# W1's split parts kept in DRAM and loaded straight into the bundles, blank pages written later, one operand's split moved from VectorE to GpSimd

**Trace summary.** How to read it: one execution, slowest core, us unless ns; L and a number is a source line. 1 busy time by engine, 2 the same in 40 slices (tenths; PEclk the granted TensorE clock), 3 DMA queues, 4 the chain that set the end, 5 groups by cost and what they waited for, 6 DMA issues and landing times. The chain is left out here.

```text
span 2069.2 us, 37024 instructions
## 1 busy us (share of the span) xinstructions
PE 1907.1 (92%) x12542; PEld 1777.4 (86%) x12542; DVE 1446.2 (70%) x2329; ACT 831.8 (40%) x1270; POOL 1421.1 (69%) x853
## 2 busy tenths in 40 slices
PE   9899989999997899889999989988899998999998
PEld 7788879888886898889998889888899998888897
DVE  4876665555655798977877779888887878533443
ACT  3433333323322554444544454544454544322321
POOL 5877767776784787768887989787878887311111
PEclk9999999999998999999999999999999999999999
DMA  9737666766664434333434333334344543511652
GB/s 236 191 122 218 193 196 193 211 199 204 193 199 147 118 97 134 96 118 109 125 94 120 99 116 104 111 107 122 112 133 127 156 126 100 187 41 41 227 185 93
DMA packets 240504, 295.02 MB, mean 143 GB/s; under 512 B 18750, under 2 KB 175166, under 8 KB 240256
## 3 DMA queue, kind: packets, MB, share of 16 engines
q1 hardware_dynamic: 235344, 277.92, 45.2%
q0 software_dynamic: 5040, 15.51, 2.3%
HBM read 211.67 MB, written 82.74 MB: 142 GB/s over the span
## 5 line engine op out<-in xcount | busy, mean ns | idle before, releaser
L787 POOL TENSOR_TENSOR BL<-stage,BH 128x1024 fp32r<-128x1024 f32 (+1 forms) x231 | 578.5, 2509 | 185.0 <-ACT BH L1035 184.7
L2210 PE MATMUL bank<-BH,OH 128*128 128x256 f32 x1344 | 394.7, 294 | 61.3 <-DVE acc L1734 55.4
L2212 PE MATMUL bank<-BL,OH 128*128 128x256 f32 x1344 | 389.0, 289 | 0.0
L2213 PE MATMUL bank<-BH,OL 128*128 128x256 f32 x1344 | 389.0, 289 | 0.0
L2210 PEld LDWEIGHTS bank<-BH,OH 128*128 128x128 f32 x1344 | 265.3, 197 | 78.0 <-DVE OL L1716 28.2
L1734 DVE SCALAR_TENSOR_TENSOR acc<-bank,Pw,acc 128x256 f32<-128x256 f32 x648 | 281.7, 474 | 64.5 <-PE bank L2213 63.3
L1035 ACT ACTIVATE BH<-stage 128x1024 fp32r<-128x1024 f32 (+1 forms) x231 | 237.0, 1026 | 194.0 <-DMA stage<-in_moe_w 150.1
L2213 PEld LDWEIGHTS bank<-BH,OL 128*128 128x128 f32 x1344 | 266.5, 198 | 0.0
L2212 PEld LDWEIGHTS bank<-BL,OH 128*128 128x128 f32 x1344 | 265.9, 198 | 0.0
L1716 DVE SCALAR_TENSOR_TENSOR OL<-V,OH 128x768 fp32r<-128x768 f32 x96 | 186.2, 1940 | 92.1 <-ACT OH L1052 92.1
L2183 PE MATMUL bank<-XHa,BH 128*128 128x384 f32 x640 | 219.4, 343 | 13.7 <-POOL BL L787 5.1
(11 more groups left out here) (260 smaller groups left out, 4506.5 us busy)
## 6 DMA issues: line engine op xcount, KB each, us to landing
sorted_rows<-blank SPq DMA_DIRECT2D x147, 257.0 KB, 3.9
stage<-sums SPq DMA_DIRECT2D x256, 128.0 KB, 2.4
stage<-sums SPq DMA_DIRECT2D x128, 256.0 KB, 3.3
stage<-in_moe_w SPq DMA_DIRECT2D x192, 128.0 KB, 2.5
stage<-in_moe_w SPq DMA_DIRECT2D x96, 256.0 KB, 3.0
w1raw<-in_moe_w SPq DMA_DIRECT2D x32, 512.0 KB, 5.9
w2raw<-in_moe_w SPq DMA_DIRECT2D x32, 512.0 KB, 5.0
sums<-Sf SPq DMA_DIRECT2D x32, 512.0 KB, 4.5
```

Source lines behind the costliest of these rows:

```text
L787: nc.gpsimd.tensor_tensor(BL[i][:, cols], stage[STAGES[s]][:, cols], BH[i][:, cols].bitcast(F32), ALU.subtract).then_inc(s_bl, 1)
L2210: mm(dst, OH[o][:, col, tok], BH[w][:, w2], start=(i < 2 and u == 0), stop=False, skip_group_check=True)
L2212: mm(dst, OH[o][:, col, tok], BL[w][:, w2], start=False, stop=False, skip_group_check=True)
L2213: last = mm(dst, OL[o][:, col, tok], BH[w][:, w2], start=False, stop=(u == 1), skip_group_check=True)
```

**Old kernel.**

| | value |
|---|---|
| median of three executions | 2066.75 us |
| the profiled execution, its own time | 2070.83 us |
| span of the profile | 2069.2 us |
| PE busy | 1907.1 us (92%) |
| DVE busy | 1446.2 us (70%) |
| POOL busy | 1421.1 us (69%) |
| ACT busy | 831.8 us (40%) |
| bytes moved by DMA | 295.02 MB, mean 143 GB/s |
| mean granted TensorE clock | 0.963 |

**Computes.**

```python
def reference(q, k, v, moe, moe2):                     # shortened
    ret = (q @ k.T / sqrt(64)) * decay_mask            # 4 batches, 8 heads, 576 positions
    x = merge_heads(ret @ v)                           # N x D = 2304 x 512

    P = exp(x @ w_gate - max)                          # dense mixture, E = 8 experts, F = 1024
    8 times: P /= P.sum(1) + 1e-9; P /= P.sum(0) + 1e-9; P *= N / E
    x = sum over e of P[:, e:e+1] * (relu(x @ w1[e]) @ w2[e])

    e = argmax(x @ w_gate2)                            # second mixture: one expert for a token
    out = softmax weight of e * (relu(x @ w1_2[e]) @ w2_2[e])
```

**Modification.**

- `sums1` gives way to `kept1`, which holds W1's seven blocks of each quarter, high and low part, written out of `W1H` and `W1L` in stage 1 in four transfers for each part. `W1H`/`W1L` of a step may be written again only when these have ended (`s_kept`).
- In stages 2 and 3 the W1 half of a bundle is loaded as high and low part straight into its tile (`load_w1_stage`), and `unit` waits for the transfer. ScalarE and GpSimd split only the W2 half (512 columns in place of 1024), and the stage buffers hold only that.
- In stage 1 only 24 blank pages are written; the other 123 are written from `blank2` in stages 2 and 3, five or six in a pair.
- In stage 1 the next step's W1 is asked for before the writes of this one.
- The low part of operand 1 moves from VectorE to GpSimd. Before it, ScalarE applies ReLU to `V22` in place.
- The loops of SP over the pairs are unrolled.

```diff
+        BW, BH, BL = [], [], []
+            t, a = place(f"BW{i}", [P, 2, 2 * D], F32R, at)
+            BH.append(t[:, 0, :])
+            BL.append(t[:, 1, :])
...
-        sums1 = nc.dram_tensor("sums1", [E, NQ, 4, P, NK * P], F32, kind="Internal").ap()
+        kept1 = nc.dram_tensor("kept1", [E, NQ, P, 2, NP, NK * P], F32, kind="Internal").ap()
...
+            def keep_w1(e, q, part):
+                k = step_no(0, e, q)
+                sp.wait_ge((s_w1h, s_w1l)[part], 3 * k + 3)
+                w, done = (W1H, W1L)[part][q % 2][:, :, :].bitcast(F32), s_kept[q % 2]
+                to = kept1[e, q][:, part, :, :]
+                for i in range(2):
+                    sp.dma_start(to[:, 3 * i, :].rearrange("p (a f) -> p a f", a=NK), w[:, i:4:2, :]).then_inc(done, 16)
+                sp.dma_start(to[:, 1:7, :].rearrange("p (g t) f -> p g t f", g=2)[:, :, 0:2, :],
+                             w[:, 6:14, :].rearrange("p (g t a) f -> p g t (a f)", g=2, t=2)).then_inc(done, 16)
+                sp.dma_start(to[:, 6, :], w[:, 4:6, :].rearrange("p a f -> p (a f)")).then_inc(done, 16)
...
             def load_ahead(e, q):
                 k = step_no(0, e, q)
-                keep_w1_sums(e, q)
-                if q in (1, 2):
+                if not (fixed(e, E - 1) and q == NQ - 1):
                     sp.wait_ge(s_w1l, 3 * k + 2)
...
+                keep_w1(e, q, 0)
+                keep_w1(e, q, 1)
...
+            def load_w1_stage(sb, e, h, s):
+                n = pair_no(sb, e, h)
...
+                elif s > 3:
+                    ready = (s_q[5], s_q[2], s_q[3])[s - 4], 2 * n + 1
+                elif fixed(n, 1):
+                    ready = s_q[(1, 6, 7, 4)[s]], 2
+                else:
+                    ready = s_q[(6, 7, 4, 1)[s]], 2 * n
+                sp.wait_ge(*ready)
+                w = buf(n, s)
+                if s == 3:
+                    for u in range(2):
+                        sp.dma_start(BW[w][:, :, u * NK * P:(u + 1) * NK * P].bitcast(F32),
+                                     kept1[e, 2 * h + u][:, :, 0 if u else NP - 1, :]).then_inc(s_w1b[w], 16)
+                else:
+                    u, at = s // 4, (0, 2, 4, 0, 1, 3, 5)[s]
+                    sp.dma_start(BW[w][:, :, 0:D].bitcast(F32).rearrange("p x (i f) -> p x i f", i=2),
+                                 kept1[e, 2 * h + u][:, :, at:at + 2, :]).then_inc(s_w1b[w], 16)
...
             def load_pair(sb, e, h, after=None):
+                n = pair_no(sb, e, h)
                 for s in range(SLOTS):
-                    load_stage(sb, e, h, s)
+                    if not fixed(n, LAST):
+                        load_w1_stage(sb, e, h, s)
+                    if not fixed(n, 0):
+                        load_w2_stage(sb, e, h, s)
                     if after and s in after:
                         after[s]()
+                    if n in PAGES and s < len(PAGES[n]):
+                        page(*PAGES[n][s])
...
             def bundle_lo(n, s):
-                i, cols = buf(n, s), columns(n)
-                pool.wait_ge(s_bh, SLOTS * n + s + 1)
-                nc.gpsimd.tensor_tensor(BL[i][:, cols], stage[STAGES[s]][:, cols], BH[i][:, cols].bitcast(F32),
-                                        ALU.subtract).then_inc(s_bl, 1)
+                i = buf(n, s)
+                pool.wait_ge(s_bh, SLOTS * (n - 1) + s + 1)
+                nc.gpsimd.tensor_tensor(BL[i][:, D:2 * D], stage[STAGES[s]][:, :, :].rearrange("p r f -> p (r f)"),
+                                        BH[i][:, D:2 * D].bitcast(F32), ALU.subtract).then_inc(s_bl, 1)
...
+            def op_lo(m, h, i):                          # on GpSimd, now for i = 1 to 5
                 pool.wait_ge(s_ophi, SLOTS * m + i + 1)
+                hi, lo = OH[OPS[i]][:, :, :].bitcast(F32), OL[OPS[i]][:, :, :]
+                src = V22[:, h:h + 2, :] if i == 1 else (SU, SV, SU, SV)[i - 2][:, :, :]
+                nc.gpsimd.tensor_tensor(lo, src, hi, ALU.subtract).then_inc(s_olp, 1)
...
+                if i == 0 and not (fixed(k, 0) or fixed(k, 1)):          # before W1H and W1L are written
+                    act.wait_ge(s_kept[s], 64 * (k - s))
...
+                if i == 1:                                               # op_hi on ScalarE
+                    nc.scalar.activation(source, source, ACT.Relu).then_inc(s_r22, 1)
+                    act.wait_ge(s_r22, m + 1)
...
-                        if s in (0, 5):                                  # VectorE
-                            op_lo(m, 1 - h, s + 1)
+                        if s == 5:
+                            op_lo(m, 1 - h, 6)
...
                 for s in range(SLOTS):                                   # TensorE
-                    pe.wait_ge(s_bl, SLOTS * n + s + 1)
+                    pe.wait_ge(s_w1b[buf(n, s)], w1_landed(n, s))
```

More of the change, by code:

```diff
@@ L66 @@
 LEAD_E = E // 2 + 1
+FILLS = ([(1, r * NT + j) for j in range(TPB, TS) for r in range(E)], [(2, r * NT + j) for j in range(TS, 2 * TS) for r in range(E)],
+         [(3, r * NT + j) for j in range(2 * TS, NT) for r in range(E)] + [(3, i) for i in range(E * NT, FILL * (E - 1))])
+PAGES = {1 + i: FILLS[0][6 * i:6 * i + 6] for i in range(4)}
+PAGES.update({5 + i: FILLS[1][5 * i:5 * i + 5] for i in range(10)})
+PAGES.update({E * NQ // 2 + 1 + i: FILLS[2][5 * i:5 * i + 5] for i in range(11)})
+PARTED = [TPB * E] + [len(f) for f in FILLS]
 SQ = 32
@@ L176, in build @@
         Tg, _ = place("Tg", [P, 4, NK, W], F32, at_rows)
-        BH, BL = [], []
+        BW, BH, BL = [], [], []
         for i, at in enumerate((base, at_w2, at_w1b, at_w2 + 8 * 2 * D)):
[L181 to L184, removed]
+            t, a = place(f"BW{i}", [P, 2, 2 * D], F32R, at)
+            BW.append(t)
+            BH.append(t[:, 0, :])
+            BL.append(t[:, 1, :])
         assert a == at_x
-        stage = [place(f"stage{i}", [P, 2 * D], F32, at_sums + 4 * 2 * D * i)[0] for i in range(3)]
+        stage = [place(f"stage{i}", [P, 2, D // 2], F32, at_sums + 4 * D * i)[0] for i in range(3)]
+        blank2, at_prod3 = place("blank2", [P, ROW], F32, at_raw + 4 * D)
         SU, a = place("SU", [P, 2, W], F32, base + 8 * 2 * D)
@@ L379, in sem @@
             return ctx.enter_context(nc.semaphore(name))
-        s_atab, s_tab, s_blank0, s_blank = sem("s_atab"), sem("s_tab"), sem("s_blank0"), sem("s_blank")
+        s_atab, s_tab, s_blank0 = sem("s_atab"), sem("s_tab"), sem("s_blank0")
+        s_fill = [sem(f"s_fill{i}") for i in range(4)]
         s_wg1, s_wg2 = sem("s_wg1"), sem("s_wg2")
@@ L411, in build @@
         s_wah, s_wal, s_xh2, s_hr, s_ht = (sem(f"s_{x}") for x in ("wah", "wal", "xh2", "hr", "ht"))
-        s_ss, s_tt, s_ts = sem("s_ss"), sem("s_tt"), sem("s_ts")
+        s_kept = [sem(f"s_kept{i}") for i in range(2)]
+        s_tt, s_ts = sem("s_tt"), sem("s_ts")
+        s_w1b = [sem(f"s_w1b{i}") for i in range(4)]
         s_stage, s_bh, s_bl = [sem(f"s_stage{i}") for i in range(3)], sem("s_bh"), sem("s_bl")
@@ L476, in buf, with w1_landed @@
             return (BUFS0 if fixed(n, 0) else BUFS)[s]
-        def columns(n):
-            return slice(D if fixed(n, LAST) else 0, D if fixed(n, 0) else 2 * D)
+        def w1_landed(n, s):
+            before = 0 if fixed(n, 0) else (48, 32, 32, 16)[buf(n, s)] + 32 * (n - 1)
+            order = BUFS0 if fixed(n, 0) else BUFS
+            return before + sum(32 if t == 3 else 16 for t in range(s + 1) if order[t] == order[s])
         def staged(n, s):
             each, at = (2, 3, 2)[STAGES[s]], (0, 0, 0, 1, 1, 1, 2)[s]
[L484 to L488, removed]
+            return 16 * (each * (n - 1) + at + 1)
         def column_at(h, u):
@@ L546, in load_ahead @@
                 load_w2(e, q)
[L547 to L552, removed]
-                n = pair_no(sb, e, h)
[L555 to L558, removed]
+            def load_w1_stage(sb, e, h, s):
+                n = pair_no(sb, e, h)
+                if fixed(n, 0):
+                    ready = ((s_p4, KS - 1), (s_l2, TS * (KS - 1)), (s_p4, KS), (s_q[5], 1), (s_q[2], 1), (s_q[3], 1),
+                             (s_l2, TS * KS))[s]
+                elif s > 3:
[10 more added lines that the diff above has]
+                                     kept1[e, 2 * h + u][:, :, 0 if u else NP - 1, :]).then_inc(s_w1b[w], 16)
+                else:
+                    u, at = s // 4, (0, 2, 4, 0, 1, 3, 5)[s]
+                    sp.dma_start(BW[w][:, :, 0:D].bitcast(F32).rearrange("p x (i f) -> p x i f", i=2),
+                                 kept1[e, 2 * h + u][:, :, at:at + 2, :]).then_inc(s_w1b[w], 16)
@@ L559, in load_stage, with load_w2_stage @@
+            def load_w2_stage(sb, e, h, s):
+                n = pair_no(sb, e, h)
+                if fixed(n, 1) and s < 3:
+                    sp.wait_ge(s_w1l, 3 * KS)
                 elif s < 3:
-                    sp.wait_ge(s_bl, SLOTS * (n - 1) + (3, 6, 5)[s] + 1)
```

(91 more changed lines are left out.)

42 lines of the change are left out of this document (17 added, 25 removed).

**Forecast.** TensorE was taken as the bound in stages 2 and 3, its idle time being what could be won. 2066.75 us less 27 us there, with stage 1 at zero, gave about 2040 us, range 2012 to 2068 us.

**After the run.** The kernel now needs 5.1% less time.

The changed kernel took 1962.36 us (median of four executions, 1960.41 to 1966.62) against 2067.86 us for the kernel before: ratio 0.9491, 95% interval 0.9457 to 0.9525, about 105 us less. The forecast was 2040 us with a range from 2012 to 2068, so the direction was right and the size was not.

What follows compares the result with a forecast made beforehand.

Steps and rivals of the forecast that it cites:

- Stage 1 was put at zero: Stage 1: bytes stay as they were and the new wait on W1's writes should be covered, so zero gain.
- the forecast 27: Stages 2 and 3: about 27 us gained from shorter TensorE waits, mostly for VectorE to add a tile into acc.
- a bit under half: Stages 2 and 3: the share of TensorE's waits expected to vanish, for a gain of about 27 us.
- 73 us: Stages 2 and 3: TensorE's waits over both stages, scaled up from 59 us over 900 us.
- The change takes one of VectorE's three OL operations in each pair away: Stages 2 and 3: a third of VectorE's OL busy time and OH waiting goes, some 2.9 us of each 34 us pair.
- may also: Stages 2 and 3: GpSimd's long operations shrinking may let VectorE's run quicker; no size given.
- The feared delays: W2's loads queue behind W1's doubled loads: 1 us of TensorE per pair to later OH and BH, stage 1 another 10 us.
- the slower side: Whole kernel: about 2080 us if W2's loads come late and stage 1 loses to writes; slower by over 0.3%, chance 0.18.
- The new wait on the stores of W1: Stage 1: the wait on W1's larger writes has about a step to land and should be covered, put at zero.

**Why the prediction was wrong.**

**What was measured.** The change took the kernel from 2067.86 to 1962.36 us, 105 us less, where 2040 us was forecast. Two causes carry nearly all of it. The main one lies in stage 1, where the request for the next step's W1 moved ahead of the store of W2's sums: this edit alone, made in the kernel before, gave 2013.88 us, 54 us less, and taking it back out of the changed kernel gave 2020.73 us, 58 us more. In stages 2 and 3, GpSimd splits half as many columns for `BL`, the low part of a bundle: with that work put back, and slightly more (each half-width BL done twice, the low part OL of operand 1 on VectorE as before the change), these stages took 1117.0 us, against 1053.3 us with BL once and 1122.1 us in the kernel before. Another 10 us were gained at the start of stage 2, where TensorE's first matmuls no longer wait for W1 to be split (42.6 us to the first `back` before, 32.8 after); these stayed when BL was done twice, and which part of the change gave them was not isolated.

**Stage 1 was put at zero; this step failed.** The prediction took the bytes of stage 1 as unchanged, looked only at the new waits and forecast no gain; stage 1 became 54.8 us shorter. The bytes were not quite unchanged either (189 GB/s over 551 us, about 104 MB, and then 229 GB/s over 497 us, about 114 MB), and this cost nothing that shows. It did not ask where in SP's ordered list each load stands. In the kernel before, two of four steps asked for W1 last; ScalarE waited up to 8.7 us for it, 79.0 us in all, with the hidden splits behind it in its list, and the trace of the kernel before has it: TensorE was idle 39.3 of stage 1's 551.3 us, 29.0 of them in front of VectorE's `c`. The prediction read no row of this. (The low clock of 0.91 from 500 to 700 us would not have led there: it was 0.94 to 0.98 up to 643 us, where stage 1 ends, and 0.79 from there to 700 us, at the start of stage 2.) The diff moved exactly this request. The rival, that the blank pages crowded the queues, is refuted both ways: with the pages left in stage 1 and W1 asked for early the stage took 498.8 us, and with the pages moved out but W1 asked for late it took 554.1 us, as long as before.

**A wait was priced at its length.** Even where the prediction saw idle time it counted only that. TensorE's idle time in stages 2 and 3 fell by 28.6 us, close to the forecast 27; but its busy time for the same matmuls fell by 22.3 us there and by 18.6 us in stage 1. After a stall of 3.9 us the granted clock was 0.50 for 5 us, which cost another 2.3 us. So some 41 us of the 105 are busy time, and the prediction had no term for it. The rise of the mean granted clock from 0.963 to 0.978 accounts for at most 33 us of this, by an estimate from the two spans; the rest was not taken apart. (The forecast of 27 us was also low by its own words: "a bit under half" of 73 us would be some 35.)

**The mechanism named for stages 2 and 3 was the wrong one.** "The change takes one of VectorE's three OL operations in each pair away" was the step that carried the 27 us, by way of shorter waits of TensorE for VectorE. With this operation put back on VectorE the changed kernel took 1951.54 us, 11 us less: the move costs time. VectorE does the operation in 1.2 us, GpSimd needs 1.9 us and ScalarE an extra ReLU of 0.83 us. That the idle time came out near the forecast was luck: it is a larger gain from the halved BL and the start of stage 2, less a loss from the moved operation. In stages 2 and 3, 1122.1 us went to 1053.3 us without the move and came back to 1070.9 us with it, by one trace of each kernel.

**What had been a side remark was the main term there.** The prediction said that VectorE's operations "may also" run quicker, and gave this no number. Between the kernel before and the changed kernel with OL on VectorE, which have the same operations in VectorE's list, the three OL of a pair went from 1.98 to 1.20 us each, and the four sums SU and SV, from which the other operands come, from 8.1 to 5.8 us together: some 4.6 us less in a pair. Adding about 5 us in a pair to VectorE's list (its OL and one SV done twice), with GpSimd left alone, took stages 2 and 3 from 1053.3 to 1133.4 us. That VectorE's longer list is how GpSimd's work cost time in the kernel before is thus well supported, though not isolated: with BL done twice VectorE's OL took 1.46 us and not 1.98, a part of the cost was a direct wait for GpSimd (15.0 us of TensorE), and no run lengthened GpSimd's work without it meeting VectorE's.

**The feared delays did not come.** ScalarE does wait longer for stage transfers (202.7 us from 700 to 1650 us for W2's, 132.3 before), as was feared for the slower side, but that did not reach TensorE, whose waits for VectorE's acc fell from 47.2 to 32.6 us there. It waited 3.5 us in all for the direct loads. The new wait on the stores of W1 was covered, as forecast: from 100 to 560 us ScalarE's first split had no idle time before it. The blank pages, twice as many bytes for W1, and a DMA share of 0.7 cost nothing that shows.

**What to carry to other kernels.**

Read every ordered list, that of the queue that issues transfers too, from the wait that stands in front of each load: a request that stands behind an unrelated wait can cost tens of microseconds with no byte more or less. Price a stall of TensorE by its length and by what it costs in busy time after it, which here was more than half as much again. Where GpSimd and VectorE both run long two-input operations out of SBUF, as here, shortening GpSimd's can help VectorE even if neither is the busiest engine, and moving work from VectorE to GpSimd has to be timed by itself, as it can hide a loss inside a gain.

**What the runs showed of the hardware that was not expected.**

- An OL operation of 128 x 768 elements on VectorE takes 0.95 us alone and 2.53 us when it meets a GpSimd operation under way; in the mean 1.98 us with BL at 1024 columns and 1.19 us with BL at 512. Operations that read PSUM kept their time (474 and 479 ns).
- With the same 12542 matmuls TensorE's busy time differed by 40 us between the two kernels, at most 33 us of it (an estimate) by the mean granted clock of 0.963 and 0.978, and a stretch of 5 us at half the clock followed a stall of 3.9 us.
- The DMA share rose from 0.40 to 0.68 and the rate from 118 to 208 GB/s in stages 2 and 3; a stage transfer of 256 KB took 4.9 to 5.5 us in place of 3.0 to 3.3, and TensorE did not see it.
